# Attention phases beside a gated MLP: a rebuilt front and a new pitch for the first unit

**Trace summary.** How to read it: one execution, slowest core, us unless ns; L and a number is a source line. 1 busy time by engine, 2 the same in 40 slices (tenths; PEclk the granted TensorE clock), 3 DMA queues, 4 the chain that set the end, 5 groups by cost and what they waited for, 6 DMA issues and landing times.

```text
span 662.0 us, 20178 instructions
## 1 busy us (share of the span) xinstructions
PE 606.5 (92%) x8173; PEld 488.5 (74%) x8173; DVE 438.8 (66%) x1288; ACT 275.7 (42%) x913; POOL 170.7 (26%) x385
## 2 busy tenths in 40 slices
PE   2477889999999999999999999999999999999973
PEld 2366778788888888787878878788888988984321
DVE  4848788878778887777676867777785444334223
ACT  5646645454544455333435433353442332230102
POOL 2676351633322333132121313212231000000000
PEclk9999989999999999999999999999999999998998
DMA  8774357695344692346562274642442799686958
GB/s 265 221 230 145 114 172 249 223 329 164 127 160 135 213 276 81 105 128 186 184 228 62 91 220 129 212 164 62 118 148 71 289 429 404 255 325 240 369 225 286
DMA packets 41196, 132.97 MB, mean 201 GB/s; under 512 B 5392, under 2 KB 11536, under 8 KB 39440
## 3 DMA queue, kind: packets, MB, share of 16 engines
q1 hardware_dynamic: 40352, 130.37, 57.6%
q10 hardware_dynamic: 752, 1.31, 0.6%
HBM read 118.55 MB, written 13.11 MB: 199 GB/s over the span
## 4 chain that ended last, share of the span: by engine, by line
PE 83%; DVE 5%; issue 3%; DMA 3%; POOL 2%; ACT 2%; SPq 1%; ACTq 0%; DVEq 0%
PE banks L666 11%; PE banks L644 11%; PE banks L646 10%; PE banks L645 10%; PE banks L667 10%; PE banks L668 10%; PE banks L620 8%; PE banks L600 7%; DMA w_sb<-w 2%; PE banks L737 2%; DVE own L973 1%; POOL prob L1211 1%; PE banks L683 1%; PE banks L724 1%; PE banks L694 1%
## 5 line engine op out<-in xcount | busy, mean ns | idle before, releaser
L1211 POOL TENSOR_SCALAR prob<-prob,inv 128x224 f32<-128x224 f32 (+8 forms) x264 | 128.4, 505 | 319.1 <-DVE inv L998 319.1
L644 PE MATMUL banks<-x_hi,w_hi 128*128 128x384 f32 x384 | 135.4, 353 | 2.9 <-POOL w_lo L1218 1.4
L646 PE MATMUL banks<-x_hi,w_lo 128*128 128x384 f32 x384 | 130.0, 339 | 0.0
L645 PE MATMUL banks<-x_lo,w_hi 128*128 128x384 f32 x384 | 129.6, 338 | 0.1
L1023 DVE SCALAR_TENSOR_TENSOR g_full<-g_a 128x384 f32<-128x384 f32 x96 | 55.6, 579 | 96.4 <-ACT g_a L886 96.1
L666 PE MATMUL banks<-w_hi,g_hi 128*128 128x512 f32 x288 | 117.8, 409 | 0.3 <-DVE y_tok L1048 0.2
L864 ACT ACTIVATE prob<-banks,shift 128x224 f32<-128x224 f32 (+8 forms) x264 | 102.0, 404 | 37.4 <-DVE shift L982 33.5
L886 ACT ACTIVATE g_a<-banks,small 128x384 f32<-128x384 f32 x96 | 55.8, 581 | 140.8 <-PE banks L646 140.8
L668 PE MATMUL banks<-w_hi,g_lo 128*128 128x512 f32 x288 | 114.2, 396 | 0.0
L667 PE MATMUL banks<-w_lo,g_hi 128*128 128x512 f32 x288 | 114.1, 396 | 0.0
L620 PEld LDWEIGHTS banks<-prob_t,v_sb 64*64 64x64 f32 x3328 | 60.0, 139 | 37.2 <-issue 37.1
(11 more groups left out here) (103 smaller groups left out, 615.1 us busy)
## 6 DMA issues: line engine op xcount, KB each, us to landing
w_lo<-w_scr SPq DMA_DIRECT2D x40, 512.0 KB, 3.3
w_hi<-w_scr SPq DMA_DIRECT2D x40, 512.0 KB, 4.8
w_sb<-w SPq DMA_DIRECT2D x7, 2048.0 KB, 12.3
qk_sb<-qk SPq DMA_DIRECT2D x32, 384.0 KB, 5.2
w_sb<-w SPq DMA_DIRECT2D x21, 512.0 KB, 9.1
v_sb<-v SPq DMA_DIRECT2D x48, 192.0 KB, 4.1
v_sb<-v SPq DMA_DIRECT2D x32, 288.0 KB, 4.4
w_raw<-w_mlp SPq DMA_DIRECT2D x16, 512.0 KB, 5.4
```

The source lines that it names most:

```text
L644: pe.matmul(o, wh, xh, start=(c == 0), stop=False)
L645: pe.matmul(o, wh, xl, start=False, stop=False)
L646: mm = pe.matmul(o, wl, xh, start=False, stop=(c == DC - 1))
L1211: pool.tensor_scalar(v_, v_, inv[:, s, hd, n:n + 1], 1.0, ALU.mult, ALU.mult).then_inc(s_norm, 1)
```

**Old kernel.**

- time, median of 3: 662.42 us
- profiled execution, its own time / span: 663.3 / 662.0 us
- TensorE busy: 606.5 us (92%)
- VectorE busy: 438.8 us (66%)
- ScalarE busy: 275.7 us (42%)
- GpSimd busy: 170.7 us (26%)
- granted TensorE clock, mean: 0.991

**Reference program.**

```python
# q, k, v: (4, 8, 576, 64); blocks of 64 positions
scores = q @ k.T / sqrt(64);  masked where block(query) < block(key)
attn = exp(scores - max);  attn /= attn.sum(-1) + 1e-9
x = (attn @ v)  -> (2304, 512)
h = x @ w_in                                   # 512 -> 2048
g = h if h >= 1, 0 if h <= -1, else (h + 1)**2 / 4
y = g @ w_out                                  # 2048 -> 512
logits = y @ phi                               # 32 slots, 4 to an expert
slot_in = softmax(logits, over tokens).T @ y
slot_out[e] = relu(slot_in[e] @ w1[e]) @ w2[e] # 8 experts
out = softmax(logits, over slots) @ slot_out
```

**Change tried.** The queries are no longer multiplied by 1/8 on GpSimd: the exp takes it as its scale, and the exchange of maxima includes it. In the four phases of the front, the exchange of maxima and sums between partition groups is a matmul with a permutation matrix (`swap`) instead of four small VectorE instructions; maxima of equal blocks of two heads are taken by one instruction (3 instead of 6); the multiplication by the reciprocals is three VectorE instructions instead of twelve on GpSimd. The front's value matmuls have four pairs of banks and four v tiles, two of them in space that the MLP uses later; those v are loaded ahead of the weights. Phases 4 to 7 start at ticks 6, 13, 20 and 27 (before: 4, 8, 12, 16), the others follow about 3.2 ticks apart. In the front, transposes stand before the next sums in VectorE's program, and value matmuls 1 and 3 and copy 3 move within their ticks.

```diff
-            SC.append(a if k < 0 else M0 - 3 + (4 * k if k < 8 else 32 + (k - 8) * 121 // 35))
+            SC.append(a if k < 0 else M0 - 1 + 7 * k if k < 4 else M0 + 26 + (k - 4) * 124 // 39)
...
-        turn_at = {SC[a] + (2 if early(a) else 5): a for a in range(PHASES)}
-        PV = [SC[a] + (3 if early(a) else 7) for a in range(PHASES)]
+        turn_at = {SC[a] + (2 if early(a) else 6 if a < 8 else 5): a for a in range(PHASES)}
+        PV = [SC[a] + (3 if early(a) else 8 if a < 8 else 7) for a in range(PHASES)]
...
-                b0 = 4 if t < M0 and pv_at[t] % 2 else 2
+                b0 = (2, 4, 0, 6)[pv_at[t]] if t < M0 else 2
...
+            load_v(2)
+            load_qk(3)
+            load_v(3)
...
-                        pe.wait_ge(s_scaled, w + 1)
+                        pe.wait_ge(s_qk[w % N_QK], QK_IN[w])
...
+            def exchange_maxima(a):
+                if a == 0:
+                    pe.wait_ge(s_swap, 4)
+                pe.wait_ge(s_own, ALL_OWN(a))
+                pe.matmul(XMAX(a), swap[1][:], own[:, a % 2, :, :].rearrange("p h n -> p (h n)"),
+                          start=True, stop=True, skip_group_check=True).then_inc(s_xmax, 1)
+
+            def exchange_sums(a):
+                pe.wait_ge(s_exp, ALL_EXPED(a))
+                pe.matmul(XSUM(a), swap[0][:], rsum[:, a % 2, :, :].rearrange("p h n -> p (h n)"),
+                          start=True, stop=True, skip_group_check=True).then_inc(s_xsum, 1)
...
-                                   bias=shift[:, a % 2, hd, n:n + 1], scale=1.0,
+                                   bias=shift[:, a % 2, hd, n:n + 1], scale=SCALE,
...
+            def normalise(a):
+                s = a % 2
+                dve.wait_ge(s_inv, INVERTED(a))
+                for n in range(BOTH):
+                    v_ = both(prob_of(a)[:, :, :], n)
+                    by = blocks_of(inv, s)[:, :, :, n].unsqueeze(3).to_broadcast([P, 2, 2, keys_of(n)])
+                    dve.tensor_tensor(v_, v_, by, ALU.mult).then_inc(s_norm, 1)
...
             def split_w_lo(f):
                 s = slot_of(f)
                 pool.wait_ge(s_whi, f + 1)
+                if f == 0:
+                    pool.wait_ge(s_norm, ALL_NORMED(PRO_PHASES - 1))
...
-            for w in range(N_QK):
-                scale_q(w)
             for t in range(TICKS):
-                if t in scale_at:
-                    scale_q(scale_at[t])
-                if t in sums_at:
+                if t in sums_at and not early(sums_at[t]):
                     normalise(sums_at[t])
```

**Outcome.** Run time went up by 3.8%.

The changed kernel took 687.26 us, the median of 4 runs (686.61 to 688.70), against 662.85 us for the kernel before, the median of its 4 runs beside them. The ratio is 1.0379, with a 95% interval of 1.0344 to 1.0415. It is slower by 3.8%, and the time lies far above the forecast range of 641 to 655 us.

The account below looks back on a forecast made before the run. The prediction took TensorE as the bound, busy 436.5 of 440 us, with gains only where it idles: 662.4 minus 9.5 us in the front's latency chain minus 5 us beside the first unit gives about 648 us, range 641 to 655.

Parts of the forecast that it names:

- VectorE, busy 299.8 of 440 us, has room for a denser pitch: Behind the first unit: VectorE has room for phases every 3.2 ticks instead of 3.5; no cost entered in the sum.
- strongest rival: Early v loads crowd out weights and denser later phases make TensorE wait for VectorE: near 667 us; slower given 0.03.
- one phase's chain: Front before the change: behind the last phase's maxima of 1.20 us, exchanges and sums of about 2.2, GpSimd multiplications of 3.49.
- the sum: Whole kernel: 662.4 us minus 9.5 on the front's path minus 5 beside the first unit, about 648 us.
- Five of the first unit's 11 us of idle time saved: Beside the first unit: a phase every seven ticks instead of four saves 5 of TensorE's 11.4 us idle.
- The phases moved behind cost TensorE the same work later: Behind the first unit: the moved phases cost TensorE the same work later; no separate time given.
- 9.5 us were forecast: Front: shortened latency chain, ending at about 30.5 us, saves 9.5 us before the first MLP matmul, which started at 39.97 us.
- the 30.5 us of the sum: Front: exps, sums, multiplications, transposes, value matmuls, copy and subtraction with their semaphores end at about 30.5 us.
- exps back to back from 8.5 to 23.5 us: Front: ScalarE's four phases of exps, 4 x 3.66 = 14.6 us, run without waits for banks or v.
- VectorE's three multiplications: Front: estimated at 1.1 us from element counts, replacing 3.5 us on GpSimd.

**Why the prediction was wrong.**

**The main cause: at the new pitch, VectorE's work between units (copies and sums for the softmax over tokens, once for each unit) falls behind a phase's work in the same tick, and TensorE waits for it.** In the profiled executions the front became 5.2 us shorter, and units 1 to 4 together 33.2 us longer. With the new pitch alone in the old kernel the time rose to 699.8 us; with the new front and the old pitch it was 660.7 us, no measurable difference to before. Of the 25 us that the change cost, moving five short calls forward in VectorE's program took back 22, of which some 6 are half clock that went with the waits (below): 687.3 us fell to 676.6 us with four of them and to 665.0 us with the fifth, the running total. TensorE's 17.5 us of waits for this work in units 1 to 4 fell to 7.2 and then 0.6 us.

The schedule makes the collision. The program puts work between units neither into a tick with value matmuls nor into the tick behind one. The phases that were moved out of the first unit must be done by the same end (the last value matmuls stand at tick 164 in both kernels), so the later phases come every three ticks with an occasional four, where threes and fours used to alternate. At a pitch of three, the free tick is the one with the next phase's maxima and the last phase's sums. Worked out from the kernels' own formulas, 13 of the 28 steps between units 0 and 4 that stand beside phases fall into such a tick, against 1 before. Only the 16 steps that VectorE does can stand behind its maxima and sums (the other 12 turn y on TensorE and ScalarE): of these it is 8, against none before. Under the change TensorE waited at each of the 8, 16.5 of the 17.5 us, and at one more running total (1.0 us). One of the 8, on VectorE, ScalarE and TensorE:

```profile
386.88 1.28 DVE L1030 TENSOR_REDUCE own<-banks 128x2 f32<-128x448 f32 x2
388.20 0.74 DVE L1043 TENSOR_SCALAR other<-own 32x4 f32<-32x4 f32 x4
...
389.17 0.71 DVE L1067 TENSOR_TENSOR rest<-rsum 32x4 f32<-32x4 f32 x4
...
390.21 0.53 DVE L1143 TENSOR_REDUCE small<-banks 128x1 f32<-128x384 f32 x1
...
391.15 0.58 ACT L965 ACTIVATE exp_all<-banks,small 96x384 f32<-96x384 f32 x1 [5.29 <-DVE small L1153]
...
392.12 0.21 DVE L1162 SCALAR_TENSOR_TENSOR small<-small 96x1 f32<-96x1 f32 x1 [0.41 <-ACT small L969]
...
392.59 1.25 PE L662 MATMUL banks<-prob_t,v_sb 64*64 64x64 f32 x72 [3.05 <-DVE small L1162]
```

The maximum of the logits (L1143) starts at 390.21 us, behind 3.3 us of maxima, exchange and sums; ScalarE's exp and the running total (L1162) follow, and only then does the program take the bank as free for the value matmuls (L662). The Trainium skill, on the page "TensorE: Matmul & The Clock Gate" in the section "Architectural detail: the array is 16× 32×32, not 1× 128×128", calls the queues of ScalarE and VectorE strict first-in-first-out. The trace agrees: with only the first four calls moved, the total was ready at 377.40 us and ran at 380.48 us, behind instructions that TensorE was not waiting for. The total itself reads no bank, and the bank's last reader was done at 377.13 us: giving the bank back there would be another way out, which no run tried.

**"VectorE, busy 299.8 of 440 us, has room for a denser pitch": this step failed.** The prediction put the cost of the denser pitch at nothing because of that mean share; it cost 17.5 us of waits and 6.3 us of half clock in units 1 to 4. The share is true and was not the limit. With the five calls moved forward, VectorE did the same 296 us of work in units 1 to 4 in 390 instead of 414 us. A busy share says how much work there is in a stretch; it does not say what stands ahead of what at the moment when another engine waits. The prediction did name a denser pitch that makes TensorE wait for VectorE as its strongest rival, at 667 us, but sized it as just the lost gain. The other half of that rival, early v loads that crowd the weights out, is not needed for the loss: the old front has no early loads, and with the new pitch it lost more.

The trace of the kernel before held a small case of it, in the rows that the prediction read as one phase's chain: the 1.20 us of maxima at 28.36 us belong to the fifth phase, and with their exchange they stand in VectorE's program ahead of the sums of the fourth, whose exps were done at 27.27 us and whose sums began at 30.56 us. (The 24 instructions of ScalarE in a phase are twelve exps and twelve reads.)

**Half clock was not in the sum.** In units 1 to 4 the change ran three stretches, together 13.6 us, at 1.2 instead of 2.4 GHz (granted clock 0.50); before there was none. TensorE was busy for 12.6 us of them, so an estimate of the loss is half of that, 6.3 us; the kernel with all five calls moved, without these stretches, is busy 6.2 us less there. Each lies at one of the three longest waits. Two of them, with the stretch before each:

```profile
203.00:206.30 3.30, 0.62 (x3) 0.19 (x1) 2.95 (x17) 1.51 (x7) 0.12 (x1) 0.99 0.24 91
206.30:209.70 3.40, 3.18 (x52) 3.14 (x53) 1.01 (x3) 0.33 (x1) 2.45 (x6) 0.50 0.02 5
...
504.00:506.60 2.60, 0.03 (x1) 0.00 (x0) 2.31 (x11) 0.53 (x2) 1.29 (x3) 1.00 0.25 61
506.60:513.40 6.80, 6.00 (x84) 5.97 (x85) 1.10 (x4) 1.92 (x9) 0.55 (x2) 0.50 0.33 87
```

TensorE was busy for 0.62 of 3.3 us and for 0.03 of 2.6 us before its clock fell (behind the start and end of a stretch stand its length and TensorE's busy time; the 0.99, 0.50 or 1.00 is the clock). With the waits gone the half clock in these units was gone too.

**"Five of the first unit's 11 us of idle time saved": wrong in sign.** TensorE idled 16.3 us there instead of 11.0. The waits before value matmuls did fall, from 10.3 to 5.7 us, but 10.6 us of waits for the MLP's gate on ScalarE came, where 0.8 us were:

```profile
PE banks L686 <- ACT g_a L936: 10.6, 6, 3.6
PE banks L662 <- issue: 5.7, 4, 3.2
```

The longest, 3.6 us, ends at 44.2 us: ScalarE does twelve exps from 38.58 to 42.5 us, with one rounding of the gate's output (0.54 us) among them, and a weight split of 1.1 us before its gate at 43.43 us. With the same front and the old pitch there is no wait for the gate in this stretch. A plausible reading is that a sparser pitch leaves steps in which TensorE has no phase work to do while ScalarE works off a phase; no run took ScalarE's exps out to show it.

**"The phases moved behind cost TensorE the same work later" was right, but then the other side has to be booked.** Three phases' value matmuls and scores left the first unit, and it became only 0.9 us shorter (2.1 us in the kernel with all five calls moved), while units 1 to 4 took up their work: in that kernel TensorE is busy there for 387.3 us at full clock, against 377.6 us before. With 17.3 us more idle time and some 6 us of half clock, these 9.7 us make up the 33.2 us by which units 1 to 4 grew under the change. So even with the waits removed, the pitch of seven ticks won nothing: 665.0 us, against 660.7 us at the old pitch with the same front.

**The front: right in direction, half the size, and spent at once.** 9.5 us were forecast, the first MLP step came 5.2 us earlier: at 34.8 us, not at the 30.5 us of the sum. The step that failed is "exps back to back from 8.5 to 23.5 us". They started at 8.76 us, but ScalarE waited 1.8 us before the third phase's exps and 2.6 us before the fourth's, and they ended at 27.6 us, 4.1 us late. Of these 4.4 us, 2.8 us are gaps of 0.6 and 2.2 us inside those phases' scores on TensorE, where the program has no semaphore to wait for; the profile names no releaser, and their cause stays open. They vary with the execution: in the three other profiled kernels with the same front they come to 2.2, 1.3 and 1.0 us, and the first MLP step starts at 34.2, 32.8 and 32.8 us. The rest lies in the chain from scores through maxima (1.1 us) and exchange (0.6 us) to the next exps, which the sum took as hidden. VectorE's three multiplications took 1.1 us as estimated. The fifth phase's scores (1.7 us), which the sum left out ahead of the first MLP step, ran beside the last copy and subtraction and cost at most 0.4 us.

With the old pitch the first MLP step came 7.2 us earlier, and 0.8 us of that was left by the medians. In the profiled executions TensorE was then busy 2.7 us longer and idle 3.1 us longer in units 0 to 4, and the rest of the kernel took 0.9 us longer. The rows show four stretches of 3.4 us at half clock in these units, where there was one; what set them off no run shows.

**What to carry to other kernels.**

Before changing a pitch, list for each piece of work on another rhythm which tick it falls into and what stands ahead of it in its engine's program there: a mean busy share of about 70% says nothing about a consumer that waits for the last instruction of one tick. Put short work that frees a buffer of the bottleneck engine ahead of long work that nobody waits for yet. Moving work out of a stretch is a gain only if the stretch becomes shorter by as much as the other one grows; and a win in a latency chain at the start should be followed to the end of the next stage before it is counted.

**What the runs showed of the hardware.**

TensorE's clock was granted at half for 3.4 to 6.8 us at waits of 2.6 to 3.4 us under the change, where TensorE is busy for 90% of the whole. It is not every such wait: the waits that ended at 44.2 us (3.6 us) and 63.3 us (2.3 us) under the change had none, those that ended at 103.0 us (2.6 us) and 120.3 us (3.2 us) had one each.

In the front the granted clock of the rows is not the speed at which TensorE ran. It reads 1.00 there, yet the 96 score matmuls of a phase take 1.73 us, against 1.22 us beside the first unit, where it reads 1.00 too:

```profile
8.45 1.73 PE L630 MATMUL banks<-qk_sb 64*32 64x32 f32 x96
...
50.66 1.22 PE L630 MATMUL banks<-qk_sb 64*32 64x32 f32 x96
```

In the execution with the new pitch and the old front, the rows show 0.50 from 12 to 16 us, and the 96 score matmuls there take 1.72 us. In the kernel before, the first MLP matmuls still follow each other at 0.32 us, at a shown clock of 1.00, and at 0.17 us from about 46 us on. A mean granted clock of 0.991 therefore leaves out slow work at the start.

VectorE's small exchange instructions (32 partitions x 12 elements) took 0.17 us as a rule, but 0.66 us each in a row while GpSimd was splitting weights:

```profile
36.31 0.66 DVE other L1043
...
37.00 0.66 DVE other L1043
```

GpSimd's split ran from 30.02 to 38.31 us in 12 pieces. The Trainium skill, page "SBUF — State Buffer", section "SBUF: two separate sides", says that VectorE and GpSimd share a pair of ports, which one instruction holds to its end while the other engine blocks; on VectorE it names instructions in a two-port mode or with two inputs in SBUF. This trace agrees with the blocking, since the small instructions took about as long as one of GpSimd's pieces, 8.29 / 12 = 0.69 us. Whether these instructions, which have one input, ran in a two-port mode is not shown.
